# Dummy products on TensorE in an attention unit, and another order of the routing between two mixtures of experts

### What is the reference?

```python
# 1. attention: a complex state S (48 x 48) per batch (4) and head (8), over 768 positions
for t in range(S):
    S_re, S_im = ar * S_re - ai * S_im + outer(k[t], v[t]), ar * S_im + ai * S_re
    y[t] = q[t] @ S_re
# 2. dense mixture: all 8 experts on all 3072 rows, weighted by P (8 rounds of balancing)
for e in range(8):
    out += P[:, e:e + 1] * (np.maximum(x @ w1[e], 0) @ w2[e])      # 384 -> 1024 -> 384
# 3. routed mixture: each row goes through the one expert of its largest logit
expert_idx = np.argmax(x @ w_gate, axis=1)
for e in range(8):
    mask = expert_idx == e
    out[mask] = gate_w[mask, None] * (np.maximum(x[mask] @ w1[e], 0) @ w2[e])
```

### Which lines change?

In the attention two products of the identity with itself (512 columns) are put into the bank of the key and value products, in the 20 units that pass a state on, after the wait for the state's last reader. Their result is overwritten by the products that follow.

In the routing the row numbers of the first two tiles are made by themselves, from a map `soon` of 2 columns, and gathered first; the wide map is completed behind that and multiplied in one go instead of two. Dummy products stand at the start (3), behind the ranking (5), behind the first rows (3) and behind the wide products (2). Some conversions are folded into the instruction before them, the load of the first tile's weights (which had been loaded ahead already) is left out, and the low part of the first tile's second weights is made at the start of the routed mixture instead of the end of the routing; the gates are put together in the routing.

```diff
@@ attention, TensorE @@
                 if passes_on(u):
                     if kept(u):
                         pe.wait_ge(state_steps, 2 * kept(u))
+                    for n in range(2):
+                        keep_warm(kvb)
                     if c and sums_state(u):
                         pe.wait_ge(state_ready, 2 * kept(u))
...
@@ route, SyncE @@
-            load(sp, 0, 0, False)
             load(sp, 1, 1, False)
@@ route, GpSimd @@
             pool.wait_ge(gathered, 1)
-            nc.gpsimd.tensor_copy(mem.now_in[:, :], gather[:, 0:2]).then_inc(index_set, 1)
-            pool.wait_ge(index_set, 1)
@@ route, TensorE @@
+            for n in range(3):
+                nc.tensor.matmul(banks[3][:, :], ones[:, :], ones[:, :].unsqueeze(1).to_broadcast([PT, BANK // PT, PT]),
+                                 start=True, stop=True)
             pe.wait_ge(pick_ready, 1)
...
             nc.tensor.matmul(rankb, tri[:, :], flat(pick), start=False, stop=True).then_inc(ranked, 1)
+            keep_warm(5)
             for t in range(NT):
                 if t % PART == 0:
                     pe.wait_ge(maps_ready, t // PART + 1)
-                last = nc.tensor.matmul(rows_of, at_row[:, t, :], at_tile[:, t, TOKEN:TAKEN + 1, :].rearrange("p a s -> p (a s)"),
+                last = nc.tensor.matmul(first_rows, at_row[:, t, :], soon[:, t, :], start=t == 0, stop=t == NT - 1)
+            last.then_inc(rows_done, 1)
+            keep_warm(3)
+            pe.wait_ge(gates_ready, 1)
+            for t in range(NT):
+                last = nc.tensor.matmul(rows_of, at_row[:, t, :], at_tile[:, t, :, :].rearrange("p a s -> p (a s)"),
                                         start=t == 0, stop=t == NT - 1)
             last.then_inc(rows_done, 1)
-            pe.wait_ge(gates_ready, 1)
-            for t in range(NT):
-                nc.tensor.matmul(gates_of, at_row[:, t, :], at_tile[:, t, GATE_HI:GATE_LO + 1, :].rearrange("p a s -> p (a s)"),
-                                 start=t == 0, stop=t == NT - 1)
+            keep_warm(2)
@@ route, VectorE @@
-            link(v.tensor_copy(tiles_i[:, :], tiles[:, :]))
...
-            link(v.tensor_copy(slot_i[:, :], slot[:, :]))
...
-            taken = at_tile[:, :, TAKEN, :]
-            link(v.tensor_tensor(taken, iota_row[:, 0:SLOTS].unsqueeze(1).to_broadcast([PT, NT, SLOTS]),
-                                 by_slot(place[:, 0, :]), ALU.is_equal))
-            v.tensor_tensor(at_tile[:, :, TOKEN, :], taken.bitcast(F32), by_slot(token[:, :]), ALU.mult)
+            link(v.tensor_tensor(soon[:, :, :], iota_row[:, 0:2].unsqueeze(1).to_broadcast([PT, NT, 2]),
+                                 place[:, 0, :].unsqueeze(2).to_broadcast([PT, NT, 2]), ALU.is_equal))
+            v.tensor_tensor(soon[:, :, :], soon[:, :, :].bitcast(F32), token[:, :].unsqueeze(2).to_broadcast([PT, NT, 2]),
+                            ALU.mult)
             for q in range(QUARTERS):
...
-            for n, value in ((GATE_HI, gate_hi), (GATE_LO, gate_lo)):
-                last = v.tensor_tensor(at_tile[:, :, n, :], taken.bitcast(F32), by_slot(value[:, :].bitcast(F32)), ALU.mult)
+            taken = at_tile[:, :, TAKEN, :]
+            link(v.tensor_tensor(taken, iota_row[:, 0:SLOTS].unsqueeze(1).to_broadcast([PT, NT, SLOTS]),
+                                 by_slot(place[:, 0, :]), ALU.is_equal))
+            dve.wait_ge(rows_done, 1)
+            v.tensor_copy(mem.now_in[:, :], first_rows).then_inc(gathered, 1)
+            for n, value in ((TOKEN, token[:, :]), (GATE_HI, gate_hi[:, :].bitcast(F32)), (GATE_LO, gate_lo[:, :].bitcast(F32))):
+                last = v.tensor_tensor(at_tile[:, :, n, :], taken.bitcast(F32), by_slot(value), ALU.mult)
             last.then_inc(gates_ready, 1)
-            dve.wait_ge(rows_done, 1)
-            part = lambda n: rows_of[:, n * SLOTS:(n + 1) * SLOTS]
-            v.tensor_copy(gather[:, :], part(TOKEN)).then_inc(gathered, 1)
...
+            dve.wait_ge(rows_done, 2)
+            part = lambda n: rows_of[:, n * SLOTS:(n + 1) * SLOTS]
+            v.tensor_copy(gather[:, :], part(TOKEN))
...
-            dve.wait_ge(w2_hi, 1)
-            v.tensor_tensor(mem.w2p[:, 1, 1, :, :], mem.raw2[:, 1, :, :], mem.w2p[:, 1, 0, :, :].bitcast(F32), ALU.subtract)
+            link(v.tensor_copy(gate2[:, :], part(GATE_HI)))
+            v.tensor_tensor(gate2[:, :], gate2[:, :], part(GATE_LO), ALU.add)
@@ routed mixture, VectorE @@
             x_low(0, 0)
...
+            nc.vector.tensor_tensor(w2p[:, 1, LO, :, :], raw2[:, 1, :, :], w2p[:, 1, HI, :, :].bitcast(F32), ALU.subtract)
```

More of the change, by code:

```diff
@@ L1189, in route @@
     absent = mem.at("absent", [PT, SLOTS], F32, mem.after)
+    soon = mem.at("at_first_slots", [PT, NT, 2], F32R, mem.after)
     assert mem.after <= RAW1
     gather, scatter, gate2, owner_i, change_i, side_i, fetch_i = table
-    rankb, totals, rows_of, gates_of = banks[0][:, 0:NT * E], banks[1][:, 0:E], banks[2][:, 0:2 * SLOTS], banks[6][:, 0:2 * SLOTS]
+    rankb, totals, first_rows, rows_of = banks[0][:, 0:NT * E], banks[1][:, 0:E], banks[2][:, 0:2], banks[6][:, 0:MAPS * SLOTS]
     wide = lambda ap: ap.unsqueeze(2).to_broadcast([PT, NT, E])
@@ L1198, in route @@
         numbers, chain, exp_done, tiles_set = map(sem, ("numbers_set", "route_chain", "route_exp_done", "tiles_set"))
-        pick_ready, ranked, maps_ready, rows_done, gates_ready, sp_passed, w2_hi = map(
-            sem, ("pick_ready", "ranked", "maps_ready", "rows_done", "gates_ready", "sp_passed", "first_w2_hi"))
-        gathered, index_set = map(sem, ("gather_rows_ready", "index_set"))
+        pick_ready, ranked, maps_ready, rows_done, gates_ready, sp_passed = map(
+            sem, ("pick_ready", "ranked", "maps_ready", "rows_done", "gates_ready", "sp_passed"))
+        gathered = sem("first_gather_rows_ready")
         block = ctx.enter_context(nc.Block())
@@ L1231, in _, with keep_warm @@
         def _(pe):
+            for n in range(3):
+                nc.tensor.matmul(banks[3][:, :], ones[:, :], ones[:, :].unsqueeze(1).to_broadcast([PT, BANK // PT, PT]),
+                                 start=True, stop=True)
             pe.wait_ge(pick_ready, 1)
             flat = lambda ap: ap[:, :, :].rearrange("p t e -> p (t e)")
+            def keep_warm(count):
+                for n in range(count):
+                    nc.tensor.matmul(banks[3][:, :], ones[:, :], ones[:, :].unsqueeze(1).to_broadcast([PT, BANK // PT, PT]),
+                                     start=True, stop=True)
             nc.tensor.matmul(totals, ones[:, :], upto[:, NT - 1, :], start=True, stop=True)
@@ L1253, in _ @@
             act.wait_ge(x_out, 16 * B)
-            nc.scalar.activation(mem.w2p[:, 1, 0, :, :], mem.raw2[:, 1, :, :], ACT.Copy).then_inc(w2_hi, 1)
+            nc.scalar.activation(mem.w2p[:, 1, 0, :, :], mem.raw2[:, 1, :, :], ACT.Copy)
         @block.vector
@@ L1282, in _ @@
             dve.wait_ge(ranked, 1)
-            link(v.scalar_tensor_tensor(out=tiles[:, :], in0=totals, scalar=float(PT - 1), in1=least[:, :],
+            link(v.scalar_tensor_tensor(out=tiles_i[:, :], in0=totals, scalar=float(PT - 1), in1=least[:, :],
                                         op0=ALU.add, op1=ALU.max))
-            link(v.tensor_copy(tiles_i[:, :], tiles[:, :]))
             link(v.tensor_scalar(tiles_i[:, :], tiles_i[:, :], 7, None, ALU.arith_shift_right))
@@ L1294, in _ @@
             link(v.tensor_reduce(slot[:, :], rank[:, :, :], AX.X, ALU.add))
-            link(v.tensor_scalar(slot[:, :], slot[:, :], -1.0, None, ALU.add))
-            link(v.tensor_copy(slot_i[:, :], slot[:, :]))
+            link(v.tensor_scalar(slot_i[:, :], slot[:, :], -1.0, None, ALU.add))
             v.tensor_scalar(place_i[:, 0, :], slot_i[:, :], 7, None, ALU.arith_shift_right)
@@ L1402, in routed_mixture @@
         y_out = [sem(f"routed_y_out{i}") for i in range(2)]
-        passed, act_passed, dve_passed, sp_passed, gate_part = map(
-            sem, ("waits_passed", "act_passed", "dve_passed", "sp_passed", "routed_gate_part"))
+        passed, act_passed, dve_passed, sp_passed = map(sem, ("waits_passed", "act_passed", "dve_passed", "sp_passed"))
         w1_hi, w1_lo, w2_hi, w2_lo, x_turned, x_hi, x_lo = map(
@@ L1464, in split_high @@
             def split_high(i, par, raw, parts, raw_in, used, count, done, mark):
-                if isinstance(i, int) and i == 0:
-                    act.wait_ge(raw_in[par], 16)
-                else:
+                if not (isinstance(i, int) and i == 0):
                     new = act.value_load(change_i[0:1, bass.ds(i, 1)], min_val=0, max_val=1)
                     side = act.value_load(side_i[0:1, bass.ds(i, 1)], min_val=0, max_val=1)
-                    act.wait_ge(raw_in[par], 8 * (i - par) + 16)
+                    act.wait_ge(raw_in[par], 8 * (i - par) + 16 * par)
                     act.wait_ge(used, count)
@@ L1533, in scale @@
                 dve.wait_ge(y_done, i + 3)
```

(2 more changed lines are left out.)

### What did one profiled run look like?

One profiled execution on the slowest core, in us unless ns is written; L12 is line 12 of the kernel. 1 busy time (PEld: TensorE's weight loads), 2 busy tenths in 40 slices (PEclk: granted clock), 3 DMA queues, 4 the chain that ended last, 5 costly groups with the idle time before them and its releaser, 6 DMA issues. The chain is left out here.

```text
span 2457.6 us, 40400 instructions
## 1 busy us (share of the span) xinstructions
PE 2259.7 (92%) x13752; PEld 2169.9 (88%) x13753; DVE 1101.6 (45%) x2258; ACT 765.5 (31%) x1362; POOL 196.6 (8%) x181
## 2 busy tenths in 40 slices
PE   0388888899999999999999999999999999799998
PEld 0276667899999999999999999999999999688897
DVE  6799997644433333333333333333333322464422
ACT  5587885512122111211111212211121112254432
POOL 0000000011010010110101101001011001122221
PEclk9877788899999999999999999999999999799999
DMA  3022121100000000000000000000000011344210
GB/s 130 24 75 82 63 73 48 50 27 27 0 27 0 26 26 0 26 23 2 26 0 26 26 0 26 0 26 26 0 26 24 2 45 39 128 141 143 84 38 23
DMA packets 44716, 96.79 MB, mean 39 GB/s; under 512 B 4101, under 2 KB 26651, under 8 KB 44640
## 3 DMA queue, kind: packets, MB, share of 16 engines
q1 hardware_dynamic: 40672, 84.97, 10.1%
q0 software_dynamic: 3968, 10.82, 1.3%
HBM read 161.83 MB, written 10.81 MB: 70 GB/s over the span
## 5 line engine op out<-in xcount | busy, mean ns | idle before, releaser
L1087 PE MATMUL bank<-x_parts,w_hi 128*128 (+1 forms) x3072 | 783.4, 335 | 0.8 <-DVEq L998 0.8
L961 ACT ACTIVATE h_hi<-bank 128x384 fp32r<-128x384 f32 x512 | 250.0, 492 | 1242.9 <-PE bank L1087 1242.8
L1087 PEld LDWEIGHTS bank<-x_parts,w_hi 128*128 128x128 f32 x3072 | 554.0, 188 | 1.1 <-DVEq L998 0.9
L1039 DVE SCALAR_TENSOR_TENSOR h_lo<-bank,h_hi 128x384 fp32r<-128x384 f32 x512 | 284.0, 557 | 572.3 <-ACT h_hi L961 572.3
L1087 PE MATMUL bank<-x_parts,w_lo 128*128 (+1 forms) x1536 | 513.8, 335 | 0.0
L1101 PE MATMUL bank<-w_hi,h_hi 128*128 128x384 f32 x1536 | 513.3, 334 | 0.0
L1101 PE MATMUL bank<-w_hi,h_lo 128*128 128x384 f32 x1536 | 513.1, 334 | 0.0
L1101 PE MATMUL bank<-w_lo,h_hi 128*128 128x384 f32 x1536 | 513.0, 334 | 0.0
L1059 DVE SCALAR_TENSOR_TENSOR mixed<-bank,gate,mixed 128x384 f32 (+1 forms) x336 | 207.6, 618 | 442.0 <-PE bank L1101 442.0
L1087 PEld LDWEIGHTS bank<-x_parts,w_lo 128*128 128x128 f32 x1536 | 288.9, 188 | 0.0
L1101 PEld LDWEIGHTS bank<-w_lo,h_hi 128*128 128x128 f32 x1536 | 288.3, 188 | 0.0
(11 more groups left out here) (211 smaller groups left out, 1923.0 us busy)
## 6 DMA issues: line engine op xcount, KB each, us to landing
routed_w_raw<-in_moe_w SPq DMA_DIRECT2D x64, 1536.0 KB, 6.6
w_raw<-in_moe_w SPq DMA_DIRECT2D x32, 768.0 KB, 6.0
q_k<-in_qk SPq DMA_DIRECT2D x24, 512.0 KB, 3.7
nus_normalised_and_decay<-in_a SPq DMA_DIRECT2D x20, 528.0 KB, 5.0
v_rows<-in_v SPq DMA_DIRECT2D x24, 192.0 KB, 2.3
mixed_rows<-mixed SPq DMA_DIRECT2D x4, 1152.0 KB, 4.6
nus_normalised_and_decay<-in_a SPq DMA_DIRECT2D x4, 432.0 KB, 4.9
routed_x<-mixed_rows,gather_now POOLq DMA_INDIRECT x31, 3.2
```

The lines of the kernel that those rows point to most:

```text
L961: nc.scalar.activation(h_parts[par][0][:, c, :], h_bank[c], ACT.Relu).then_inc(h_hi, 1)
L1039: nc.vector.scalar_tensor_tensor(out=h_parts[par][1][:, c, :], in0=h_bank[c], scalar=0.0, in1=h_parts[par][0][:, c, :].bitcast(F32), op0=A ...
L1087: last = nc.tensor.matmul(h_bank[c].rearrange("p (u s) -> p u s", u=SUB), w1_parts[half][w][:, k, c * PT:(c + 1) * PT], mem.x[:, bass.ds(b ...
```

### How long did it take before?

| what | value |
|---|---|
| time, median of 3 runs (lowest to highest) | 2461.63 us (2453.49 to 2461.7) |
| the profiled execution, its own time and its span | 2459.31 us, 2457.6 us |
| TensorE busy, VectorE busy, ScalarE busy, whole span | 2259.7, 1101.6, 765.5 us |
| 100 to 455 us (355 us): TensorE, VectorE, ScalarE busy; granted clock | 294.72, 316.79, 259.60 us; 0.77 |
| 2105 to 2120 us: granted clock | 0.52 |
| 2120 to 2130 us: granted clock | 0.50 |
| 2130 to 2150 us: granted clock | 0.76 |
| the 24 products of L1241 in the routing | 5.3 us |

### What was expected?

VectorE was taken to bound the attention (at most 38 us to win), loads the first routed tiles. 2461.6 - 7 (attention) - 3.3 (routing: -2.8 + 0.9 - 0.4 - 1) gave near 2451 us, range 2439 to 2461 us.

### Faster or slower?

The kernel now needs 0.55% less time.

The changed kernel takes 2445.61 us, median of 7 runs (2441.58 to 2446.66), against 2459.94 us before (7 runs, 2453.49 to 2461.7). The ratio is 0.9945, 95% interval 0.9935 to 0.9955. The profiled executions have spans of 2444.9 and 2457.6 us, so they show 12.7 us of the 14.3 us between the medians.

| stretch (by the starts of instructions) | before | after | difference |
|---|---|---|---|
| start to the scores of unit 18, the first of the last batch | 406.12 us | 406.56 us | +0.4 |
| from there to the first product of the dense mixture | 73.9 us | 63.6 us | -10.3 |
| from there to VectorE's first instruction of the routing | 1626.0 us | 1626.4 us | +0.4 |
| from there to the last group of second products | 338.09 us | 334.88 us | -3.2 |

A forecast was written before the change was run, and what follows sets the result against it.

The forecast's parts named there:

- The mechanism: Attention: TensorE idles before the key and value products, its clock falls to half, the unit loses some 5 us; dummies shorten the gap.
- the larger term: Attention: the dummies' net gain, taken as 7 us, against 3.3 us in the routing.
- VectorE's waits for scores: Attention, 100 to 455 us: VectorE waits 13.3 us for scores, of which 7 us was taken as net gain.
- The 38 us of VectorE's idle time: Attention, 100 to 455 us: VectorE busy 316.79 of 355 us, so at most 38 us can be won.
- The price of a dummy: Attention, 20 of 24 units: two dummies cost about 2 * 0.49 = 1 us at full clock, nothing where TensorE idles.
- The last unit: Attention's end: the stage was taken to run up to about 458 us, its busy time read from 100 to 455.
- leaving out the first load: Routing: one load leaves SyncE's queue, where the second began 2.77 us behind the first; -2.8 us.
- the maps: Routing: two 0.93 us passes over the wide map leave the path, three come onto it behind the first rows; +0.9 us.
- the two conversions: Routing: two conversions, taken as 0.2 us each, go; -0.4 us.
- the products for the first rows: Routing: 24 row products at clock 0.50 took 5.3 us; warmed, they lose about 1 us on the path.
- The way to the slower side: Attention: clock falls despite dummies, 20 * 2 us of them at half clock, giving about 2476 us; chance of slower 0.07.
- about half the cases: Attention: with dummies shortening TensorE's gap to some 3 us, the clock was expected to hold in about half the cases.

### Why was the prediction right, and where it was not?

**The time.** 2451 us was forecast, in a range of 2439 to 2461, and 2445.61 us was measured. 10.3 us were forecast to be won, 7 in the attention and 3.3 in the routing; the profile shows 9.9 and 3.2 (the dense mixture lost 0.4). The mechanism was right: TensorE idles in front of the key and value products, its clock falls to half, and the dummies keep it up. The place, and with it the size of the larger term, was wrong: that 9.9 us came out near 7 is luck, since the 7 us were taken from a wait that gave hardly any of it.

**The main cause of the measured outcome** is the last batch of the attention, the six units after which no decays are left for VectorE to multiply. From its first scores to the dense mixture it takes 63.6 us instead of 73.9, with the granted clock at 0.98 instead of 0.80. With the dummies in that batch alone (and the new routing) the kernel took 2445.75 us, the same as with the whole change; with them in the three batches before it alone, 2454.91 us; without any in the attention, 2456.02 us. In the traces the stretch took 63.5 to 63.7 us in the three kernels with full dummies in all of its units that pass a state on, and 73.9 to 74.4 us in the three kernels without. In it TensorE waits 0.7 us for key rows instead of 6.5. With dummies of 8 columns instead of 512 at the same place it took 77.1 us: it is the work that counts, not the place.

**The step that failed: the gain was taken from VectorE's waits for scores.** The prediction counted 13.3 us of such waits between 100 and 455 us and took 7 us of them as won. They fell only to 10.9 us, and not where the time was won: in the first three batches from 5.4 to 1.8 us, and unit 18 was reached no earlier (406.56 us instead of 406.12); from there to the dense mixture, where the 10.3 us were won, from 10.2 to 9.1 us. Over all traces unit 18 is reached at 406.56, 407.0 and 402.65 us with dummies in the first three batches (mean 405.4) and at 406.12, 401.72, 406.44, 403.94 and 409.97 us without (mean 405.6). VectorE has 270 us of work in the first 298 us there. That it sets the pace there fits these numbers, but is argued: TensorE's wait for scaled keys and queries, 13.4 us before and 21.4 us after, is 12.7 to 19.8 us in the five traces without those dummies and 15.6 to 22.4 us in the three with them. A small gain there is not excluded. At the start of unit 17, one unit earlier, the kernels with these dummies are some 3 us ahead in the mean (384.2 us instead of 387.2), and unit 17, whose length changes by 5 us from run to run (last section), was a long one in two of these three traces and in one of the five others. In the times, dummies in the first three batches alone are 1.1 us faster than none in the attention, and with dummies in the last batch alone it makes no difference whether the others have them (2445.75 and 2445.61 us). The 38 us of VectorE's idle time were named as the bound of the gain for the whole stretch; that they were worth most in the last 50 us, where VectorE has slack and the chain through TensorE sets the pace, was not seen, though a table by stage would have shown it.

**The price of a dummy was read wrongly.** Four matmul records of 1.95 us together were taken for four products of 0.49 us; they are two, since each of these products leaves two records (the kernel issues two there, and 16 key and value products where the profile counts 32). Two dummies cost 1.96 us at full clock, not 1 us. That is seen in unit 22, which had no wait to fill: 10.4 us instead of 8.6. The slip cost little, it seems, since the pair then fills more of an idle stretch: 3.35 us became 0.69 in unit 19.

**The last unit was not in the sum.** The forecast let the attention end at about 458 us and read its waits up to 455; the dense mixture begins at 480.01 us, and the last unit at 462.14. It has no dummies and gained 6.0 us, more than any other: VectorE came 5.7 us earlier to its scores, TensorE's wait there fell from 2.47 to 0.66 us, and the clock held to the end. With dummies only in unit 19 this unit took 16.2 us instead of 11.9: most of what it gains hangs on the units between.

**The routing came out as summed, 3.2 us against 3.3 us.** By its terms, read from the traces and not tested one by one: leaving out the first load was to give 2.8 us and gave 2.5; the maps were to cost 0.9 us and cost 1.1; the two conversions gave 0.4 us as said; the products for the first rows, from the first map of rows to the copy of their result, were to give 1 us and gave 1.8 (4.54 us instead of 6.37). Without the routing's dummies the copy comes 1.85 us later, so their clock is what pays there. 0.5 us of the sum of 3.7 us was given back behind, by what is not shown; the first-layer products of the second tile ran 6.98 us instead of 4.46, at a granted clock of 0.60, while those of the first tile went from 6.59 to 4.46.

**The way to the slower side did not come.** It held that the clock falls in spite of the dummies, with 40 us of them at half clock and some 2476 us in all; the step from the 40 us to this time was not worked out. The clock was expected to hold in about half the cases, and held in more: the key and value products ran at half clock in eight units before, and in two after, one of them in part. These are units 9 and 13, where 2.35 and 2.49 us of the wait were left behind the dummies (21.5 and 20.4 us). Such units all lie in the first three batches after the change, where a lost clock did not show in the time.

The Trainium skill says in "TensorE: Matmul & The Clock Gate", Part 1: The HAM clock gate, that the slow clock is the state of rest and activity releases it, and it gives two levels for the two states, 1.2 and 2.4 GHz. The trace of the kernel before agrees: the granted clock is 0.50 behind the wait of unit 19, 1.00 in unit 22, which had no wait, and 0.66 over the whole of unit 19, which holds both. The section "HAM oscillation" of the same page of the Trainium skill describes a loop that waits in every round and so starts every round slow; units 1, 3, 7, 9, 13 and 15 of the kernel before are such rounds (3.65 to 4.22 us idle, then 1.95 us for products that take 1.14).

### What carries over to other kernels?

Dummy products pay where TensorE's own chain sets the pace and a short wait would cost it its clock; where another engine was busy nine tenths of the time they raised the granted clock from 0.76 to 0.87 and no run here resolves a gain, so make the table of busy times by stage before pricing them. Give each unit that has a wait its own dummies, enough to leave little of the wait (1.96 us of them left 0.69 us of 3.35 in unit 19), and expect their full price in a unit that has none. Count how many records one product leaves before taking a duration from a group of them.

### What did the runs show of the hardware that was not expected?

Whether the clock stays low for long after a wait differs from run to run of the same instructions. At the end of the third batch TensorE waits some 5 us for the squares in every kernel; the unit then took 17.3 to 17.8 us in five traces and 22.4 to 22.9 us in three. Five of the eight kernels have no dummies in the first three batches and so the same instructions up to there: 17.3, 17.8, 17.3, 17.3 and 22.4 us. The other three have them there: 22.9, 22.9 and 17.8 us. Before:

```profile
395.60 3.60 PE L702 MATMUL bank<-squares,ident 128*128 128x512 f32 x4 [4.77 <-ACT squares L582]
399.04 0.73 PE L694 MATMUL bank<-w_gate,x_whole 128*128 128x8 f32 x6
```

After:

```profile
390.80 3.78 PE L702 MATMUL bank<-squares,ident 128*128 128x512 f32 x4 [5.03 <-ACT squares L582]
394.37 1.29 PE L694 MATMUL bank<-w_gate,x_whole 128*128 128x8 f32 x6
...
402.89 3.75 PE L706 MATMUL bank<-ident 128*128 128x512 f32 x4
```

In both the four records of the squares are slow (four such records take 1.95 us at full clock). Before, the clock was back for the next products (0.73 us); after, it stayed low to 406 us, and the 5.1 us by which unit 17 had begun earlier were gone. Shorter waits than these cost the clock too: 1.93 us in the unit behind unit 19 when only unit 19 had dummies, 2.47 us in the last unit of the kernel before. That this chance makes the spread of the times (2453.49 to 2461.7 us before) is argued, not shown. What fits it is that the runs with dummies in the first three batches alone come in two groups some 4 us apart, the faster with the higher granted clock (0.975 to 0.980 against 0.967 to 0.968).
